# Attention before two MoE layers: v extended by its product with the first gate's rows, in place of gate products of x

### What is the reference?

```python
# attention: 4 batches x 8 heads, 768 positions, head size 64; window of 128 and 4 sink positions
a = np.exp(scores - max); a = a / (sum(a) + 1e-9)
x = (a @ v)                                  # rows of 8 heads x 64 = 512 columns
# first MoE
logits = x @ w_gate + modality_bias[modality_id]     # w_gate: 512 x 8
e_idx = argmax(logits); out = gate_w * (relu(x @ w1[e]) @ w2[e])
# second MoE: the same products, experts of capacity 384 filled in order of the logits
```

### What does the change do?

The host gives v with eight columns of zeros behind each block's 64, and also v transposed. For each pair TensorE multiplies the transposed v of both heads with the gate's rows (`gate_v`; `wg1_sb` has the rows of one head in the upper half of the partitions and of the other in the lower, zeros elsewhere), and VectorE copies the products into the eight columns of `v_sb` and `v_sink` (`extend_v`). The output matmuls then have 72 columns, of which the last eight are the head's part of the logits. `normalize` scales these into `head_logits` and adds them to `logits1`. `transpose_x`, `gate_x`, `copy_x`, `add_logits` and the separate code for the last pair are gone.

```diff
-        v_sink = [sb(f"v_sink{a}", [P, D]) for a in range(2)]
+        v_sink = [sb(f"v_sink{a}", [P, DE]) for a in range(2)]
         x_pair = sb("x_pair", [P, QB, P])
-        x_pair_t = sb("x_pair_t", [P, QB // 2, P])
-        wg1_sb = sb("wg1", [P, DC, E])
+        head_logits = sb("head_logits", [P, QB, E])
+        wg1_sb = sb("wg1", [P, DC, 2 * E])
...
             def load_v(a, pair):
                 sp.dma_start(v_sb[a][:].rearrange("p t d -> p (t d)"), v[pair * 2 + a]).then_inc(v_loaded[a], 16)
-                sp.dma_start(v_sink[a][0:SINK], v[pair * 2 + a, 0:SINK, 0:D]).then_inc(v_loaded[a], 16)
+                sp.dma_start(v_sink[a][0:SINK], v[pair * 2 + a, 0:SINK, 0:DE]).then_inc(v_loaded[a], 16)
+
+            def load_vt(pair):
+                for a in range(2):
+                    sp.dma_start(vt_raw[a * D:(a + 1) * D], vT[pair * 2 + a]).then_inc(vt_loaded, 16)
 
...
+            for a in range(2):
+                sp.dma_start(wg1_sb[a * D:(a + 1) * D, :, a * E:(a + 1) * E],
+                             wg1.rearrange("(c a p) e -> a p c e", a=2, p=D)[a]).then_inc(params_loaded, 16)
+            load_vt(0)
...
                 load_next_v(n, 0)
                 if not last:
                     load_next_qk(n + 1, 0)
+                    sp.wait_ge(vg_ready, n + 2)
+                    load_vt(n + 2)
                 load_next_v(n, 1)
 
...
             def outputs(n, g):
                 a, i = g // QB, g % QB
                 if i == 0:
-                    pe.wait_ge(v_loaded[a], n * 32 + 32)
+                    pe.wait_ge(vg_copied, n * 2 + a + 1)
 
                     pe.wait_ge(normed, n * 2 + a + 1)
                 pe.wait_ge(pt_copied[g % 2], n * QB + g // 2 + 2)
-                o = o_ps[a][:, i * D:(i + 1) * D]
+                o = o_ps[a][:, i * DE:(i + 1) * DE]
                 if i == 0:
                     mm = pe.matmul(o, probs_t[g % 2][:, 0:P], v_sb[a][:, 0], start=True, stop=True)
                 else:
@@ -773,22 +780,14 @@
                     mm = pe.matmul(o, probs_t[g % 2][:, 2 * P:3 * P], v_sink[a][:], start=False, stop=True)
                 mm.then_inc(pv_done, 1)
 
-            def transpose_x(n, half):
-
-                pe.wait_ge(normed, n * 2 + 2)
-
-                pe.wait_ge(xt_copied, n * 2 + half + 1)
-                pe.wait_ge(logits_added, n * 2 + half + 1)
-                for j in range(QB // 2):
-                    mm = pe.transpose(xg_ps[:, j * P:(j + 1) * P], x_pair[:, half * (QB // 2) + j], ident[:])
-                mm.then_inc(xt_ready, 1)
-
-            def gate_x(n, half):
-                pe.wait_ge(xt_copied, n * 2 + half + 2)
-                for j in range(QB // 2):
-                    mm = pe.matmul(xg_ps[:, 384 + (half * 3 + j) * E:384 + (half * 3 + j + 1) * E], x_pair_t[:, j],
-                                   wg1_sb[:, (n + PPB - 1) % PPB], start=True, stop=True)
-                mm.then_inc(part_logits, 1)
+            def gate_v(n, tiles):
+                if 0 in tiles:
+                    pe.wait_ge(vt_loaded, n * 32 + 32)
+                for i in tiles:
+                    mm = pe.matmul(vg_ps[:, i * 2 * E:(i + 1) * 2 * E], vt_raw[:, i * P:(i + 1) * P],
+                                   wg1_sb[:, n % PPB], start=True, stop=True)
+                if QB - 1 in tiles:
+                    mm.then_inc(vg_ready, 1)
 
             def pair(n, last):
                 for g in range(G):
@@ -797,28 +796,19 @@
                         scores(n, g + SB)
                     if g >= 1:
                         outputs(n, g - 1)
-                    if g in (3, 6):
-                        transpose_x(n, g // 3 - 1)
-                    if g in (4, 7):
-                        gate_x(n, g // 3 - 1)
+                    if g in (8, 9) and not last:
+                        if g == 8:
+                            pe.wait_ge(vg_copied, n * 2 + 2)
+                        gate_v(n + 1, range((g - 8) * QB // 2, (g - 7) * QB // 2))
                 outputs(n, G - 1)
 
             for g in range(SB):
                 scores(0, g)
-            pe.wait_ge(params_loaded, 16 * (3 + MODS))
+            pe.wait_ge(params_loaded, 16 * (4 + MODS))
+            gate_v(0, range(QB))
             with pe.Fori(0, PAIRS - 1) as n:
                 pair(n, False)
             pair(PAIRS - 1, True)
-            transpose_x(PAIRS, 0)
-            for j in range(QB // 2):
-                mm = pe.transpose(scores_ps[0][:, j * P:(j + 1) * P], x_pair[:, QB // 2 + j], ident[:])
-            mm.then_inc(tail_x_ready, 1)
-            gate_x(PAIRS, 0)
-            pe.wait_ge(tail_x_copied, 1)
-            for j in range(QB // 2):
-                mm = pe.matmul(xg_ps[:, 384 + (3 + j) * E:384 + (4 + j) * E], probs_t[0][:, j * P:(j + 1) * P],
-                               wg1_sb[:, (PAIRS + PPB - 1) % PPB], start=True, stop=True)
-            mm.then_inc(part_logits, 1)
 
 
             pe.wait_ge(choice_ready, 1)
...
                 dve.wait_ge(pv_done, n * G + (a + 1) * QB + 2)
 
+                o = o_ps[a][:, 0:QB * DE].rearrange("p (i d) -> p i d", d=DE)
+                dve.tensor_tensor(head_logits[:], o[:, :, D:DE], prob_sum[a][:].unsqueeze(2).to_broadcast([P, QB, E]),
+                                  ALU.mult)
                 dve.wait_ge(x_stored, n * 16 + 16)
-                dve.wait_ge(xt_ready, n * 2 + 3)
-                dve.tensor_tensor(x_pair[:, :, a * D:(a + 1) * D],
-                                  o_ps[a][:, 0:QB * D].rearrange("p (i d) -> p i d", d=D),
+                dve.tensor_tensor(x_pair[:, :, a * D:(a + 1) * D], o[:, :, 0:D],
                                   prob_sum[a][:].unsqueeze(2).to_broadcast([P, QB, D]), ALU.mult).then_inc(normed, 1)
-
-            def copy_x(n, half):
-                dve.wait_ge(xt_ready, n * 2 + half + 2)
-                dve.tensor_copy(x_pair_t[:].rearrange("p i f -> p (i f)"), xg_ps[:, 0:QB // 2 * P]).then_inc(xt_copied, 1)
-
-            def add_logits(n, half):
-                dve.wait_ge(part_logits, n * 2 + half + 1)
-                at = (n + PPB - 1) // PPB * QB + half * (QB // 2)
-                dst = logits1[:, bass.ds(at, QB // 2)]
-                dve.tensor_tensor(dst, dst, xg_ps[:, 384 + half * 24:384 + half * 24 + 24].rearrange(
-                    "p (j e) -> p j e", e=E), ALU.add).then_inc(logits_added, 1)
+                dve.drain()
+                dst = logits1[:, bass.ds((n + PPB) // PPB * QB, QB)]
+                dve.tensor_tensor(dst, dst, head_logits[:], ALU.add)
+
+            def extend_v(n, a):
+                dve.wait_ge(vg_ready, n + 1)
+                dve.wait_ge(v_loaded[a], n * 32 + 32)
+                vg = vg_ps[:, 0:QB * 2 * E].rearrange("p (i a e) -> p i a e", a=2, e=E)
+                dve.tensor_copy(v_sb[a][:, :, D:DE], vg[:, :, a])
+                dve.tensor_copy(v_sink[a][0:SINK, D:DE], vg[0:SINK, 0, a]).then_inc(vg_copied, 1)
 
             def pair(n, first, last):
                 for g in range(G):
@@ -1314,12 +1298,14 @@
                         copy_probs(n, g)
                     if g == 1 and not first:
                         normalize(n - 1, 1)
-                    if g in (3, 6):
-                        copy_x(n, g // 3 - 1)
-                    if g in (5, 8):
-                        add_logits(n, g // 3 - 1)
+                    if g == 4:
+                        extend_v(n, 1)
                     if g == QB + 1:
+                        if first:
+                            dve.wait_ge(bias_added, 1)
                         normalize(n, 0)
+                    if g == 10 and not last:
+                        extend_v(n + 1, 0)
 
...
             mask_scores(0, 0)
             mask_scores(0, 1)
+            extend_v(0, 0)
             pair(0, True, False)
-            dve.wait_ge(bias_added, 1)
             with dve.Fori(1, PAIRS - 1) as n:
                 pair(n, False, False)
             pair(PAIRS - 1, False, True)
             normalize(PAIRS - 1, 1)
-            copy_x(PAIRS, 0)
-            dve.wait_ge(part_logits, PAIRS * 2 + 2)
-            last = logits1[:, (PAIRS + PPB - 1) // PPB * QB:(PAIRS + PPB - 1) // PPB * QB + QB]
-            dve.tensor_tensor(last, last, xg_ps[:, 384:384 + QB * E].rearrange("p (j e) -> p j e", e=E), ALU.add)
...
-        "v_tiles": np.ascontiguousarray(v.reshape(B * H, S // P, P, D).transpose(0, 2, 1, 3)).reshape(B * H, P, S // P * D),
+        "v_tiles": np.ascontiguousarray(np.concatenate([v.reshape(B * H, S // P, P, D).transpose(0, 2, 1, 3), np.zeros(
+            (B * H, P, S // P, inputs["moe_w_gate"].shape[1]), v.dtype)], axis=3)).reshape(B * H, P, -1),
+        "vT": np.ascontiguousarray(v.reshape(B * H, S, D).transpose(0, 2, 1)),
...
```

(25 more changed lines are left out.)

### Where does the old version spend its time?

How to read it: one execution, slowest core, us unless ns; L and a number is a source line. 1 busy time by engine, 2 the same in 40 slices (tenths; PEclk the granted TensorE clock), 3 DMA queues, 4 the chain that set the end, 5 groups by cost and what they waited for, 6 DMA issues and landing times.

```text
span 1039.9 us, 21517 instructions
## 1 busy us (share of the span) xinstructions
PE 934.4 (90%) x6502; PEld 809.8 (78%) x6503; DVE 590.9 (57%) x1893; ACT 460.0 (44%) x1019; POOL 502.6 (48%) x464
## 2 busy tenths in 40 slices
PE   5999999999659999999999995338999999999997
PEld 4998989989647888887888884237788888887996
DVE  3766677666655665556555573687555565552110
ACT  4777767777433333335333352014353443534531
POOL 8444544445025322225322225045686966869761
PEclk9999999999859999999999998557999999999999
DMA  6565555654365111115211110052533325333510
GB/s 141 136 157 144 146 145 135 157 144 116 119 220 172 43 51 41 41 44 171 68 47 45 41 41 32 4 193 82 194 139 114 121 102 198 135 113 122 195 48 31
DMA packets 56930, 114.02 MB, mean 110 GB/s; under 512 B 7616, under 2 KB 24128, under 8 KB 56896
## 3 DMA queue, kind: packets, MB, share of 16 engines
q1 hardware_dynamic: 47680, 86.19, 27.5%
q0 software_dynamic: 9216, 27.39, 7.7%
HBM read 93.52 MB, written 20.04 MB: 109 GB/s over the span
## 4 chain that ended last, share of the span: by engine, by line
PE 79%; issue 5%; DVE 4%; DVEq 3%; POOL 3%; DMA 3%; ACT 1%; POOLq 1%; ACTq 0%; SPq 0%
PE ps_bank L1015 5%; PE ps_bank L1031 5%; PE ps_bank L862 4%; PE ps_bank L864 4%; PE ps_bank L863 4%; PE ps_bank L881 4%; PE ps_bank L1033 4%; PE ps_bank L1032 4%; PE ps_bank L883 4%; PE ps_bank L882 4%; PE ps_bank L1017 4%; PE ps_bank L1016 4%; PE ps_bank L754 3%; PE ps_bank L743 3%; PE ps_bank L771 3%
## 5 line engine op out<-in xcount | busy, mean ns | idle before, releaser
L1498 DVE CUSTOM_DVE_ANT_0 sb_moved<-ps_bank,sb_gate_row 128x512 bf16<-128x512 f32 x208 | 131.0, 686 | 86.4 <-ACT ps_bank L1153 81.6
L1074 ACT ACTIVATE sb_probs<-sb_masked,sb_neg_max 128x260 f32<-128x260 f32 (+1 forms) x192 | 94.3, 491 | 67.0 <-DVE sb_neg_max L1274 60.9
L529 POOL TENSOR_TENSOR sb_kl<-sb_k_raw,sb_kh 128x768 fp32r<-128x768 f32 x32 | 58.6, 1832 | 120.6 <-ACT sb_kh L1087 120.4
L617 POOL TENSOR_TENSOR sb_w2l<-sb_w_raw,sb_w2h 128x1024 fp32r<-128x1024 f32 x44 | 105.9, 2422 | 7.1 <-ACT sb_w2h L1130 4.5
L670 POOL TENSOR_TENSOR sb_w1l<-sb_w_raw,sb_w1h 128x1024 fp32r<-128x1024 f32 x32 | 76.5, 2415 | 39.9 <-ACT sb_w1h L1125 39.7
L1274 DVE CUSTOM_DVE_ANT_0 sb_masked<-ps_bank,sb_mask 128x260 f32<-128x260 f32 (+1 forms) x192 | 75.7, 400 | 33.6 <-PE ps_bank L743 31.3
L1015 PE MATMUL ps_bank<-sb_xh,sb_w1h 128*128 128x384 f32 x256 | 92.0, 359 | 2.8 <-ACT sb_h L1198 2.3
L881 PE MATMUL ps_bank<-sb_w2h,sb_hh 128*128 128x512 f32 x208 | 85.7, 412 | 2.7 <-issue 2.7
L862 PE MATMUL ps_bank<-sb_w1h,sb_xh 128*128 128x512 f32 x208 | 85.2, 409 | 2.1 <-DVE sb_xl L1485 1.8
L1017 PE MATMUL ps_bank<-sb_xh,sb_w1l 128*128 128x384 f32 x256 | 86.8, 339 | 0.0
L1016 PE MATMUL ps_bank<-sb_xl,sb_w1h 128*128 128x384 f32 x256 | 86.7, 339 | 0.0
(11 more groups left out here) (310 smaller groups left out, 2465.2 us busy)
## 6 DMA issues: line engine op xcount, KB each, us to landing
sb_w_raw<-w1b SPq DMA_DIRECT2D x8, 2048.0 KB, 8.7
sb_w_raw<-w2b SPq DMA_DIRECT2D x8, 2048.0 KB, 11.0
sb_q_raw<-qT SPq DMA_DIRECT2D x64, 192.0 KB, 3.5
sb_k_raw<-kT SPq DMA_DIRECT2D x64, 192.0 KB, 3.6
sb_v<-v_tiles SPq DMA_DIRECT2D x32, 192.0 KB
x_rows<-sb_x_pair SPq DMA_DIRECT2D x16, 384.0 KB, 3.6
sb_w_raw<-w1a SPq DMA_DIRECT2D x3, 2048.0 KB, 9.0
sb_w_raw<-w2a SPq DMA_DIRECT2D x3, 2048.0 KB, 9.8
```

What stands on the lines that cost most here:

```text
L1498: dve.tensor_tensor_reduce(product_rows[:, x], y_shown[:], gate_row[:, x], 1.0, 0.0, ALU.mult, ALU.add, logits_sum[:, x:x + 1])
```

### How long did it take before?

| | |
|---|---|
| median of three runs | 1041.88 us |
| profiled execution: time, span | 1041.66 us, 1039.9 us |
| PE, PEld busy | 934.4 us (90%), 809.8 us (78%) |
| DVE, ACT, POOL busy | 590.9 us, 460.0 us, 502.6 us |
| chain that ended last | PE 79%, issue 5%, DVE 4%, DVEq 3%, POOL 3%, DMA 3% |
| DMA | 114.02 MB, mean 110 GB/s |

### What did the forecast say?

The prediction took a loop through GpSimd's subtraction for q and VectorE's normalization to bound attention heads; 1041.9 + 14 (heads) - 2.4 (tail) + 2 (start) gave about 1055 us; it predicted 1054, range 1039 to 1060.

### Did it help?

New time over old: 1.0264, so slower.

The changed kernel took 1068.86 us, median of four runs (1066.95 to 1072.43), against 1041.79 us; the ratio is 1.0264, with a 95% interval from 1.0234 to 1.0294. The profiled execution took 1072.43 us, the slowest of the four; its span is 1070.7 us.

A forecast was written before the change was run, and what follows sets the result against it.

The forecast's parts named there:

- a loop sets a head's length: Attention: GpSimd's subtraction for q, VectorE's tiny addition, normalization, mask, exponential, transposes and next high k form a loop, closing twice a pair.
- six fewer transposes a pair would buy little: Attention, TensorE: the transposes of x run beside the loop; removing six saves at most 2 x 0.50 us a pair.
- eight more columns cost next to nothing: Output matmuls: a gate pass of 8 columns takes about as long as an output pass of 64.
- overlapped, I put the whole at 0.45 us a head: Normalization: added product, drain and addition of 48 elements lengthen each head by 0.45 us, about 14 us for 31.
- the sum: Whole kernel: 1041.9 + 14 for the heads - 2.4 for the tail + 2 for the start, about 1055 us.
- the start: Before the loop: twelve gate passes (1.7 us) and VectorE's wait for v's new columns lose about 2 us.
- the tail: From last normalization to last addition to the logits: 3.4 us becomes about 1.0, so 2.4 us less.
- The way to a faster kernel that the prediction named: First head: VectorE's tiny addition precedes GpSimd's q, saving 0.4 us or more; about 1038 us if additions cost 0.2; faster: 0.18.

### Why was the prediction right in its direction and wrong in its size?

The prediction was 1054 us, slower than before, in a range up to 1060 us; 1068.86 us were measured. The main cause of the measured outcome is a drain and an addition of 48 elements that the change puts between VectorE's normalization and its next mask. They account for 24 of the 27 us: with the addition alone moved three steps later, the drain left out, and all the rest of the change kept, the kernel took 1044.43 us, beside 1041.42 us of the kernel before.

The mechanism that bounds a head was right. The prediction said that the attention looks bound by TensorE (it is busy 95% of a pair of heads), but that a loop sets a head's length, in which VectorE's tiny addition to the sums ends only with GpSimd's subtraction for q, and reciprocal, normalization, mask, exponential and transposes follow until the next high part of k. With that tiny addition and the drain behind it left out of the changed kernel the time fell to 1021.69 us and heads from 8.72 us to between 7.1 and 7.9. The Trainium skill, in "SBUF — State Buffer", section "Who interferes with whom", says that a `tensor_scalar` of VectorE which uses both of its port pairs and a GpSimd instruction exclude each other for a whole instruction, and lists copies, casts and `tensor_scalar` as the ones that can. The traces agree: the addition of 6 elements a lane took 1.50 to 1.60 us under the subtraction and 0.16 us in the last pair, where GpSimd has no q to split, and the reciprocal took 0.18 us under it.

That six fewer transposes a pair would buy little was right: with the addition moved, and so without them and without the longer chain, a head at full clock took 8.05 us, against 8.12 before. With the transposes kept and only the new VectorE operations added to the kernel before, it took 8.65 us, and with the change 8.72 us. That eight more columns cost next to nothing was right too: two passes of an output product took 0.39 us with 72 columns as with 64.

The step "overlapped, I put the whole at 0.45 us a head", for the product, the drain and the addition, was too small. It measured 0.60 us, 17.4 us over the 29 heads from the third high part of k to the last. The product, which was part of the 0.45 us, cost nothing on the chip, where it fills a gap behind the reciprocal; the drain with the addition was priced too low and took 0.66 us between normalization and mask (1.13 us instead of 0.47). Their own prices were right: the gap behind the drain is 0.26 us and the addition 0.21, put at 0.28 and 0.20. What the sum left out is that the mask, which used to start 0.09 us before the normalization ended, now starts 0.11 us behind the addition's end.

The step that failed is the sum: it had no term for TensorE's clock. The prediction took the heads as if the granted clock stayed at 1.00, as it had in every head of the kernel before. With the measured sizes of its own terms (17.4 for the heads, 3.1 for the start, 3.4 less for the tail) the sum gives 1059 us, still inside the range; the clock took the time out of it. In the changed kernel TensorE stands idle 2.6 us a pair instead of 0.7, with gaps of 0.8 and 1.5 us among them, and in 20 of the 29 heads the granted clock was below 1.00, down to 0.59, between the two levels of 1.2 and 2.4 GHz; these heads took up to 11.7 us. That is 12.9 us of the profiled execution, the slowest of four. With the gaps partly filled by transposes that nobody reads, the clock was 1.00 in every head of the profiled execution and the kernel took 1058.65 us, 10 us less, and inside the predicted range. The Trainium skill, in "TensorE: Matmul & The Clock Gate", section "What's actually happening", calls the lower clock the default that activity lifts. That agrees with the run in which added work made the kernel 10 us faster. The longer chain goes with most of the fall, the removed transposes alone with little: with the addition moved the transposes are gone just the same, and in its fastest execution one head of 29 had a lowered clock, though the nine others had lower mean clocks, 0.928 to 0.941 against 0.949; with the transposes kept and the chain lengthened the clock fell to 0.50.

The start was put at 2 us and cost 3.1; the gate passes of the first pair took 2.74 us instead of 1.7, at a granted clock of 1.00, which would account for 1.0 of the 1.1 us missed; why they took so long stays open. The tail was put at 2.4 us less and gave 3.4, of which 2.65 lie behind the last output matmul. The rest wasn't followed up.

The way to a faster kernel that the prediction named, VectorE reaching its tiny addition ahead of GpSimd's subtraction for q in the first head of a pair, didn't come: it began 0.24 us behind GpSimd's subtraction and was held for 1.60 us. In the kernel before, that head's addition came late and took only 0.24 us, but ended with the subtraction too, so that the chain behind it began at the same point of the loop.

### What carries over to other kernels?

Taking work from the busiest engine is worth little where a loop through other engines sets the pace; find the operation of the loop whose end doesn't depend on its own start, and count what the change puts behind it. An operation of 0.2 us that has to wait for its predecessor's drain cost three times that in this chain, and nothing once it stood three steps later. When such a loop gets longer, the idle time it leaves on TensorE has a price of its own in the granted clock; read that column by stage, and if it was at 1.00 with few gaps before, give its fall a place in the sum.

### What did the runs show of the hardware that I had not expected?

The granted clock fell after idle gaps of TensorE that are short beside a head. In the changed kernel they are 0.8 and 1.5 us long, 2.6 us of idle time in a pair of heads of 17.4 us, and the clock of a head fell as low as 0.59. With the three VectorE operations added to the kernel before, TensorE idled 1.6 us in a pair of 17.3 us, and the clock stood at 0.50 through whole heads. With the gaps of the changed kernel partly filled, 1.35 us in a pair of 17.4 us, it stayed at 1.00 in the profiled execution. With the addition moved, 1.3 us in a pair of 16.1 us, it fell in one head of 29. Filling the gaps took the fall away, but the deepest fall did not come with the most idle time; how deep and how often it falls stays open.

The fall is uneven from run to run: the ten executions with the addition moved lie between 1038.57 and 1053.47 us, with mean clocks of 0.949 and 0.928, while the kernel before stays within 3.2 us. A head that takes 8.63 us at full clock, TensorE busy for 8.2 of them, took 14.6 us at 0.50 (the three operations added to the kernel before); in the changed kernel a head of 8.73 us, TensorE busy for 6.9, took 10.5 us at 0.59.
